# Fused attention and mixture kernel: the routing chain between two matmul stages rewritten, its first tile turned in two parts

**Profiler page.** How to read it: one execution, slowest core, us unless ns; L and a number is a source line. 1 busy time by engine, 2 the same in 40 slices (tenths; PEclk the granted TensorE clock), 3 DMA queues, 4 the chain that set the end, 5 groups by cost and what they waited for, 6 DMA issues and landing times.

```text
span 959.3 us, 14586 instructions
## 1 busy us (share of the span) xinstructions
PE 917.2 (96%) x4980; PEld 783.1 (82%) x4980; DVE 413.9 (43%) x687; ACT 345.6 (36%) x639; POOL 520.4 (54%) x259
## 2 busy tenths in 40 slices
PE   3999999999999999999999889999999999999995
PEld 2999999999788877777777768888888888888884
DVE  2999999999622232223222555222222222222221
ACT  2888888888522121112111302222222221112220
POOL 1667866765293000000039059897939398894653
PEclk8999999999999999999999889999999999999998
DMA  8657576555480010001040612654132325231683
GB/s 229 167 137 179 126 198 171 132 125 145 145 301 1 1 44 0 1 1 45 1 176 0 220 45 69 196 229 149 72 134 87 116 104 197 91 141 47 182 222 55
DMA packets 47624, 112.24 MB, mean 117 GB/s; under 512 B 6325, under 2 KB 6409, under 8 KB 47562
## 3 DMA queue, kind: packets, MB, share of 16 engines
q1 hardware_dynamic: 35338, 85.66, 29.1%
q0 software_dynamic: 6176, 14.43, 6.2%
q10 hardware_dynamic: 6048, 11.27, 3.1%
HBM read 68.69 MB, written 24.42 MB: 97 GB/s over the span
## 4 chain that ended last, share of the span: by engine, by line
PE 87%; DVE 7%; ACT 2%; issue 1%; DMA 1%; SPq 1%; POOLq 0%; ACTq 0%; DVEq 0%
PE PT L1275 6%; PE O L1289 6%; PE Y L1547 6%; PE Y L1549 6%; PE H L1526 6%; PE H L1528 6%; PE H L1527 6%; PE Y L1548 6%; PE HP L1366 5%; PE HP L1368 5%; PE HP L1367 5%; PE YP L1386 4%; PE YP L1388 4%; PE YP L1387 4%; PE SP L1264 3%; PE SP L1265 3%
## 5 line engine op out<-in xcount | busy, mean ns | idle before, releaser
L577 POOL TENSOR_TENSOR W<-RAW,NIL 128x2048 fp32r<-128x2048 f32 (+1 forms) x44 | 144.8, 3292 | 242.0 <-DMA RAW<-in_w_dram 241.9
L630 POOL TENSOR_TENSOR W<-RAW,W 128x2048 fp32r<-128x2048 f32 (+1 forms) x44 | 184.8, 4199 | 3.4
L1000 DVE TENSOR_TENSOR HP<-HP,SG 128x512 f32<-128x512 f32 x48 | 33.6, 699 | 166.5 <-ACT SG L806 166.5
L1547 PE MATMUL Y<-W,THH 128*128 x248 | 99.5, 401 | 2.0 <-DVE THL L1194 2.0
L915 DVE TENSOR_TENSOR PLO<-PT,PHI 128x512 fp32r<-128x512 f32 x144 | 98.0, 685 | 6.8 <-ACT PHI L764 4.5
L1526 PE MATMUL H<-W,TXH 128*128 x248 | 99.3, 400 | 0.4 <-DVE TXL L1188 0.4
L873 ACT ACTIVATE THH<-TH 128x512 fp32r<-128x512 f32 x62 | 33.7, 596 | 180.0 <-DVE STG L1199 161.6
L1549 PE MATMUL Y<-W,THL 128*128 x248 | 97.0, 391 | 0.0
L1528 PE MATMUL H<-W,TXL 128*128 x248 | 96.8, 390 | 0.0
L1527 PE MATMUL H<-W,TXH 128*128 x248 | 96.7, 390 | 0.0
L1548 PE MATMUL Y<-W,THH 128*128 x248 | 96.5, 389 | 0.0
(11 more groups left out here) (220 smaller groups left out, 1905.9 us busy)
## 6 DMA issues: line engine op xcount, KB each, us to landing
RAW<-in_w_dram SPq DMA_DIRECT2D x32, 1024.0 KB, 10.1
result_slots<-ZERO SPq DMA_DIRECT2D x1, 7936.0 KB
result_slots<-STG ACTq DMA_DIRECT2D x31, 256.0 KB
RAW<-in_w_in_dram SPq DMA_DIRECT2D x4, 1024.0 KB, 7.1
RAW<-in_w_out_dram SPq DMA_DIRECT2D x4, 1024.0 KB, 5.6
QF<-in_qt_dram SPq DMA_DIRECT2D x8, 384.0 KB, 5.3
KF<-in_kt_dram SPq DMA_DIRECT2D x8, 384.0 KB, 3.1
VF<-in_vt_dram SPq DMA_DIRECT2D x8, 384.0 KB, 5.3
```

The lines of the kernel that those rows point to most:

```text
L577: pool.tensor_tensor(out, src, nil.to_broadcast(shape), ALU.add).then_inc(done, 1)
L630: pool.tensor_tensor(W[:, bass.ds(part + WPART + off, size)], RAW[slot * 2 + which][:, bass.ds(off, size)], W[:, bass.ds(part + off, size) ...
L1547: pe.matmul(Y2[:, :], THH[:, c, :], wh, start=(c == 0), stop=False)
```

**Old kernel.**

| what | value |
|---|---|
| median of 3 runs | 961.54 us (961.39 to 962.83) |
| the profiled execution's own time | 961.1 us |
| span of the profile | 959.3 us |
| busy share of TensorE, VectorE, ScalarE, GpSimd | 96%, 43%, 36%, 54% |
| copy of the last logits (LG) starts | 539.69 us |
| index of all slots (IDX) written | 559.96 us |
| first expert matmul starts | 567.37 us |

**Reference program.**

```python
# layer 1: q, k, v 2 x 8 x 768 x 64; tokens see tokens of the same 6-bit bucket
# layer 2: x 1536 x 512, w_in 512 x 2048, w_out 2048 x 512
h = x @ w_in
x = (h * (1.0 / (1.0 + np.exp(-1.702 * h)))) @ w_out
# layer 3: N, D, E, F = 1536, 512, 8, 1024
logits = x @ w_gate
noise_scale = np.log1p(np.exp(x @ w_noise))
noisy_logits = logits + noise_scale * noise
top2 = np.argpartition(-noisy_logits, 2, axis=1)[:, :2]
top2_l = np.take_along_axis(noisy_logits, top2, axis=1)
top2_l = top2_l - top2_l.max(-1, keepdims=True)
top2_w = np.exp(top2_l)
top2_w /= top2_w.sum(-1, keepdims=True) + 1e-09
for e in range(E):
    for k in range(2):
        mask = top2[:, k] == e
        h = np.maximum(x[mask] @ w1[e], 0.0)
        out[mask] += top2_w[mask, k, None] * (h @ w2[e])
```

**Modification.** The splits of slot numbers into tile and place go through float32 rounding by a large constant (ROUND) and no longer through integers. The softplus guard is a maximum within the step that adds one. The one-hot rows OHP come from 12 `tensor_scalar` operations of 128 columns per choice in place of one `tensor_tensor` of 1536 columns. The product by PCOL moves to ScalarE. The table of which expert each tile has (STEPX, ENDS) is computed after IDX. Tile 0 is turned in two halves in two PSUM banks, and its matmuls start once the first half is split. The numbers of filler matmuls go from 18, 14, 14, 6 to 16, 10, 8, 3. The semaphores of the gathers are shared between tiles that share a buffer.

```diff
+    ROUND = 1.5 * 2.0 ** 30
+    NEXT = (P - 1) / 2.0
...
+        def first_x(k):
+            return (TX, Y2)[k][:, 0:DM // 2].rearrange("p (c n) -> p c n", n=P)
...
-            pool.iota(IOP[:, :], pattern=[[1, P]], base=0, channel_multiplier=0,
+            pool.iota(IOP[:, :], pattern=[[-1, P]], base=0, channel_multiplier=0,
-            pool.iota(IOS[:, :], pattern=[[1, SL]], base=0, channel_multiplier=0,
+            pool.iota(IOS[:, :], pattern=[[P, SL]], base=0, channel_multiplier=0,
-            pool.affine_select(out=TRI[:, :, :], in_=TRI[:, :, :], compare_op=ALU.is_ge, fill=0.0,
+            pool.affine_select(out=TRI[:, :, :], in_=TRI[:, :, :], compare_op=ALU.is_gt, fill=0.0,
...
+            for c in range(TOPK):
+                act.wait_ge(cols_ready, 2 * c + 1)
+                act.activation(MVI[:, 1, c, :, :], OHT[:, c, :, :], ACT.Copy, scale=PCOL[:, :]).then_inc(pcols_ready, 1)
+
+            def x_first():
+
+                act.wait_ge(tx_half, 1)
+                act.activation(TXH[:, 0:DC // 2, :], first_x(0), ACT.Copy).then_inc(xh_half, 1)
+                act.wait_ge(tx_ready, 1)
+                act.activation(TXH[:, DC // 2:DC, :], first_x(1), ACT.Copy).then_inc(xh_ready, 1)
 
...
+            then(dve.memset(MB[:, NT:NT + 1, :], 0.0))
             dve.scalar_tensor_tensor(out=RA[0][:, :, :], in0=xn, scalar=-1.0, in1=xn, op0=ALU.mult, op1=ALU.max)\
                .then_inc(abs_ready, 1)
-            then(dve.tensor_scalar(RA[4][:, :, :], xn, 0.0, None, ALU.max))
             dve.wait_ge(exp_ready, 1)
-            dve.tensor_scalar(RA[2][:, :, :], RA[1][:, :, :], 1.0, None, ALU.add).then_inc(one_plus, 1)
+            dve.tensor_scalar(RA[2][:, :, :], RA[1][:, :, :], 1.0, 1.0 + 2.0 ** -23, ALU.add, ALU.max).then_inc(one_plus, 1)
             dve.wait_ge(one_plus, 1)
             then(dve.tensor_scalar(RA[5][:, :, :], RA[2][:, :, :], -1.0, None, ALU.add))
-            then(dve.tensor_scalar(RA[6][:, :, :], RA[5][:, :, :], 0.0, None, ALU.is_equal))
-            then(dve.tensor_tensor(RA[7][:, :, :], RA[5][:, :, :], RA[6][:, :, :], ALU.add))
-            then(dve.reciprocal(RA[8][:, :, :], RA[7][:, :, :]))
+            then(dve.reciprocal(RA[8][:, :, :], RA[5][:, :, :]))
             then(dve.tensor_tensor(RA[9][:, :, :], RA[8][:, :, :], RA[1][:, :, :], ALU.mult))
             dve.wait_ge(ln_ready, 1)
-            then(dve.tensor_tensor(RA[10][:, :, :], RA[3][:, :, :], RA[6][:, :, :], ALU.add))
-            then(dve.tensor_tensor(RA[11][:, :, :], RA[10][:, :, :], RA[9][:, :, :], ALU.mult))
-            then(dve.tensor_tensor(RA[12][:, :, :], RA[11][:, :, :], RA[4][:, :, :], ALU.add))
+            then(dve.tensor_tensor(RA[11][:, :, :], RA[3][:, :, :], RA[9][:, :, :], ALU.mult))
+            then(dve.scalar_tensor_tensor(out=RA[12][:, :, :], in0=xn, scalar=0.0, in1=RA[11][:, :, :],
+                                          op0=ALU.max, op1=ALU.add))
             then(dve.tensor_tensor(RA[13][:, :, :], RA[12][:, :, :], NZ[:, :, :], ALU.mult))
             then(dve.tensor_tensor(RA[14][:, :, :], RA[13][:, :, :], xl, ALU.add))
 
                                           op0=ALU.mult, op1=ALU.add))
             pick(RA[16], RB[1], RA[7], RA[8], RB[5], RA[17])
             dve.tensor_tensor(RB[2][:, :], RB[1][:, :], RB[0][:, :], ALU.subtract).then_inc(gap_ready, 1)
-            then(dve.memset(MB[:, :, :], 0.0))
             dve.tensor_tensor(MB[:, 0:NT, :], RA[15][:, :, :], RA[17][:, :, :], ALU.add).then_inc(picks_ready, 1)
 
             dve.wait_ge(gap_exp, 1)
             then(dve.tensor_tensor(WT[:, 1, :], RB[3][:, :], WT[:, 0, :], ALU.mult))
 
             dve.wait_ge(ranks_ready, 1)
-            then(dve.tensor_scalar(RI[0][:, :], LP[:, NT * E:(NT + 1) * E], float(P - 1), None, ALU.add))
-            then(dve.tensor_scalar(RI[1][:, :], RI[0][:, :], P.bit_length() - 1, None, ALU.arith_shift_right))
-            then(dve.tensor_copy(RC[0][:, :], RI[1][:, :]))
-            then(dve.tensor_tensor(RT[:, :, :], TRI[:, :, :],
-                                   RC[0][:, :].rearrange("p (o e) -> p o e", o=1).to_broadcast([P, E, E]), ALU.mult))
-            then(dve.reduce_sum(RC[1][:, :], RT[:, :, :], AX))
-            then(dve.tensor_tensor(RC[2][:, :], RC[1][:, :], RC[0][:, :], ALU.subtract))
-
+            then(dve.tensor_scalar(RC[3][:, :], LP[:, NT * E:(NT + 1) * E], NEXT, ROUND, ALU.add, ALU.add))
             then(dve.scalar_tensor_tensor(
-                out=RA[18][:, :, :], in0=RC[2][:, :].rearrange("p (o e) -> p o e", o=1).to_broadcast([P, NT, E]),
-                scalar=float(P), in1=LP[:, 0:NT * E].rearrange("p (t e) -> p t e", e=E), op0=ALU.mult, op1=ALU.add))
+                out=RT[:, :, :], in0=RC[3][:, :].rearrange("p (o e) -> p o e", o=1).to_broadcast([P, E, E]),
+                scalar=-ROUND, in1=TRI[:, :, :], op0=ALU.add, op1=ALU.mult))
+            then(dve.reduce_sum(RC[2][:, :], RT[:, :, :], AX))
+            then(dve.tensor_tensor(RA[18][:, :, :], RC[2][:, :].rearrange("p (o e) -> p o e", o=1).to_broadcast([P, NT, E]),
+                                   LP[:, 0:NT * E].rearrange("p (t e) -> p t e", e=E), ALU.add))
             for c, picked in ((0, RA[15]), (1, RA[17])):
                 step_of = dve.tensor_tensor(RP2[:, c, :, :], RA[18][:, :, :], picked[:, :, :], ALU.mult)
                 step_of.then_inc(r_step, 1)
                 count[0] += 1
             dve.wait_ge(r_step, count[0])
             then(dve.reduce_sum(SF[:, :, :], RP2[:, :, :, :], AX))
-            then(dve.tensor_copy(SI[0][:, :, :], SF[:, :, :]))
-            then(dve.tensor_scalar(SI[1][:, :, :], SI[0][:, :, :], P - 1, None, ALU.bitwise_and))
-            then(dve.tensor_copy(PI[:, :, :], SI[1][:, :, :]))
+            then(dve.tensor_scalar(WR[0][:, :, :], SF[:, :, :], -NEXT, ROUND, ALU.add, ALU.add))
+            dve.scalar_tensor_tensor(out=WR[1][:, :, :], in0=WR[0][:, :, :], scalar=-ROUND, in1=SF[:, :, :],
+                                     op0=ALU.add, op1=ALU.subtract).then_inc(rows_ready, 1)
+            dve.wait_ge(rows_ready, 1)
 
             def spread(col, n):
                 return col.rearrange("p (t o) -> p t o", o=1).to_broadcast([P, NT, n])
 
-            iop = IOP[:, :].rearrange("p (o n) -> p o n", o=1).to_broadcast([P, NT, P])
             ios = IOS[:, :].rearrange("p (o n) -> p o n", o=1).to_broadcast([P, NT, SL])
             dve.wait_ge(y_stored, 16 * NBLK)
-            dve.tensor_tensor(OHP[:, 0, :, :], iop, spread(PI[:, 0, :], P), ALU.is_equal).then_inc(rows_ready, 1)
-            then(dve.tensor_scalar(SI[2][:, :, :], SI[0][:, :, :], SHIFT, None, ALU.arith_shift_right))
-            then(dve.tensor_copy(TI[:, :, :], SI[2][:, :, :]))
+            def rows(c):
+
+                for t in range(NT):
+                    last = dve.tensor_scalar(OHP[:, c, t, :], IOP[:, :], WR[1][:, c, t:t + 1], None, ALU.is_equal)
+                last.then_inc(rows_ready, 1)
+
+            rows(0)
+            then(dve.tensor_scalar(TI[:, :, :], WR[0][:, :, :], -ROUND, None, ALU.add))
             for c in range(TOPK):
-                then(dve.tensor_tensor(OHT[:, c, :, :], ios, spread(TI[:, c, :], SL), ALU.is_equal))
+                dve.tensor_tensor(OHT[:, c, :, :], ios, spread(TI[:, c, :], SL), ALU.is_equal).then_inc(cols_ready, 1)
+                dve.wait_ge(cols_ready, 2 * c + 1)
                 dve.tensor_tensor(MVI[:, 0, c, :, :], OHT[:, c, :, :], spread(TCOL[:, c, :], SL), ALU.mult)\
                    .then_inc(cols_ready, 1)
-                dve.tensor_scalar(MVI[:, 1, c, :, :], OHT[:, c, :, :], PCOL[:, :], None, ALU.mult).then_inc(cols_ready, 1)
                 if c == 0:
-                    dve.tensor_tensor(OHP[:, 1, :, :], iop, spread(PI[:, 1, :], P), ALU.is_equal).then_inc(rows_ready, 1)
-
+                    rows(1)
...
+            then(dve.tensor_scalar(RC[0][:, :], RC[3][:, :], -ROUND, 1.0 / P, ALU.add, ALU.mult))
+            then(dve.scalar_tensor_tensor(out=RC[1][:, :], in0=RC[2][:, :], scalar=1.0 / P, in1=RC[0][:, :],
+                                          op0=ALU.mult, op1=ALU.add))
+
+            dve.wait_ge(idx_psum, 1)
+            then(dve.tensor_copy(IXF[:, :], IPS[:, SL:2 * SL]))
+            dve.scalar_tensor_tensor(out=IDX[:, :], in0=IPS[:, 0:SL], scalar=float(P), in1=IXF[:, :],
+                                     op0=ALU.mult, op1=ALU.add).then_inc(idx_ready, 1)
...
-            dve.wait_ge(idx_psum, 1)
-            then(dve.tensor_copy(IXF[:, :], IPS[:, SL:2 * SL]))
-            dve.scalar_tensor_tensor(out=IDX[:, :], in0=IPS[:, 0:SL], scalar=float(P), in1=IXF[:, :],
-                                     op0=ALU.mult, op1=ALU.add).then_inc(idx_ready, 1)
...
-            x_part(0)
+            dve.wait_ge(xh_half, 1)
+            dve.tensor_tensor(TXL[:, 0:DC // 2, :], first_x(0), TXH[:, 0:DC // 2, :].bitcast(F32), ALU.subtract)\
+               .then_inc(xl_half, 1)
+            dve.wait_ge(xh_ready, 1)
```

(44 more changed lines are left out.)

**Effect.** New time over old: 1.0042, so close to no change.

The changed kernel takes 966.70 us (median of 11 runs, 964.48 to 967.75) against 962.28 us before (11 runs beside it, 960.77 to 963.50). The ratio is 1.0042, 95% interval 1.0031 to 1.0052: slower by 4.4 us.

What follows compares the result with a forecast made beforehand. One serial VectorE chain between the last logits and expert tile 0 was taken as the bound. Chain 2.9 us plus halved tile 0.8 gave 3.7, less some 1.6 for the clock: net about 2.1, so 959.4 us, range 957.5 to 961.3.

Steps and rivals of the forecast that it cites:

- Whatever ends the chain earlier moves the end one for one, unless TensorE then works more slowly.: Between last logits and expert tile 0, some fifty dependent VectorE steps bound the kernel; time saved there passes through fully.
- The sum of the chain: VectorE steps from the last logits to the index: savings of all rewritten or moved steps, 2.9 us together.
- The guard against zero: On the VectorE chain: loses three small steps of 0.2 to 0.3 us each, 0.8 us saved.
- the tile counts: On the VectorE chain: lose three small steps, 0.6 us saved.
- the split of positions: On the VectorE chain, positions into row and tile: loses two small steps, 0.4 us saved.
- the products moved to ScalarE: Two products by PCOL, 0.23 us each, run on ScalarE beside a VectorE product of 0.56: 0.4 us saved.
- The row comparisons: Two wide VectorE comparisons (1.76 and 1.67 us) each become twelve small ones of 0.12 us, saving 0.3 us twice.
- The 0.1 us for the index step: At the end of the chain: the index step no longer queues behind the routing table, 0.1 us saved.
- The gather and the halved tile: Before tile 0: with 8 fillers the first gather alone binds, so 2.9 us pass through; turning in halves saves 0.8 more.
- The clock: TensorE at tile 0: a gap of nearly 2 us, then about 3.3 us at low clock, some 1.6 us lost.
- The strongest way to the other side: Small comparisons cost 0.2 us each and low clock lasts tile 0's first 24 matmuls (4.6 us lost): 964.4 us.

**Why the prediction was wrong.**

The forecast was 959.4 us, a gain of 2.1; the kernel took 966.70 us, 4.4 slower than before. The main cause was priced at nothing in the sum: the change computes the routing table (four VectorE steps) behind the slot index, which the forecast counted as 0.1 us gained, and that pushed a maximum over 12 numbers, which stands ahead of tile 0's subtraction in VectorE's program, under GpSimd's weight split (two operations of 128x2048, called its parts here). It took 4.11 us instead of 0.17, until the split's first part ended, and TensorE stood idle for 4.3 us ahead of tile 0's first matmul: this is the hold-up. With the five steps that end in it moved behind tile 0's subtractions the changed kernel took 960.03 us; with only GpSimd's split held back until tile 0 was ready, 960.77 us; with the routing table put back alone, 960.56 us (kernel before beside them: 961.71, 961.71 and 962.25). With the routing table moved alone, the kernel before went from 962.25 to 968.97 us.

**"Whatever ends the chain earlier moves the end one for one, unless TensorE then works more slowly."** This is the step that failed. The chain was followed to the index, then to the gather, and what VectorE still has to do before tile 0 comes back to it was given no time. But its program has sixteen steps between the index and that subtraction, and the move of the table made them twenty. From the index to the maximum it was 4.8 us before and 6.0 after; from the index to the split 6.5 us in both. The trace of the kernel before had both halves of the answer. It showed the margin of 1.7 us, and it showed such holds, later, where they cost nothing (timeline of VectorE, kernel before):

```profile
578.31 0.15 DVE L1213 TENSOR_SCALAR BOUND<-ENDF 128x1 f32<-128x1 f32 x1
578.50 2.10 DVE L1214 TENSOR_SCALAR SB<-SB,BOUND 128x12 f32<-128x12 f32 x1
580.64 0.17 DVE L1215 TENSOR_TENSOR SB<-SB 128x12 f32<-128x12 f32 x1
580.85 4.48 DVE L1216 CAST SLOTS<-SB 128x12 int32<-128x12 f32 x1
```

Two steps on 12 numbers take 2.10 and 4.48 us, and end where the two parts of GpSimd's split end, as its timeline in the same kernel shows (576.96 + 3.61 = 580.57 and 580.64 + 4.65 = 585.29 us):

```profile
576.96 3.61 POOL L577 TENSOR_TENSOR W<-RAW,NIL 128x2048 fp32r<-128x2048 f32 x1
580.64 4.65 POOL L630 TENSOR_TENSOR W<-RAW,W 128x2048 fp32r<-128x2048 f32 x1
```

The Trainium skill, "SBUF — State Buffer", section "SBUF: two separate sides", states the rule: VectorE and GpSimd share a pair of SBUF ports under a lock and do not split its bandwidth. A GpSimd operation contends for it with a VectorE operation in a mode that uses both ports and, where the GpSimd operation reads SBUF, with one that has two SBUF inputs; whichever starts first keeps the pair for its whole instruction. The trace agrees on how long the hold lasts and on whom it strikes: the maximum, both inputs in SBUF, is held till the end of the split's first part (568.78 and 568.74 us), while tile 0's subtraction with one input in PSUM took 0.41 us in the midst of the second part (from 569.03 us). It does not agree on who was first: by the records the maximum started 0.45 us ahead of the split, and still it was the maximum that waited.

**The sum of the chain, 2.9 us.** The forecast added up what each rewritten step saves. Measured from the copy of the last logits to the start of the index step, the chain is 1.95 us shorter. The guard against zero, the tile counts, the split of positions and the products moved to ScalarE gave about what was forecast (0.9, 0.6, 0.4 and 0.4 us), and 0.2 us came unforecast between the marks of the picks and their ranks. The row comparisons, one wide step turned into twelve small ones, did not: 0.17 us each, 2.04 and 1.95 us for the two sets against 1.76 and 1.67 before, so 0.6 us lost where 0.6 was counted as gained. The estimate of 0.12 us came from a step three times as wide that took 0.23, and the cost hardly fell with the width. The 0.1 us for the index step no longer behind the routing table did not come: it starts 0.3 us after its matmuls in both.

**The gather and the halved tile.** Both terms held. With 8 filler matmuls in place of 14 (their results are not read, they only keep TensorE busy) TensorE waits for the gather (2.0 us in the changed kernel), and the earlier index passes through, with 0.3 us more: from the index to the transposes it was 5.2 us before and 4.9 after. From the transposes of tile 0 to the first expert matmul it was 2.4 us before and 1.7 with nothing held up: 0.7 against 0.8 forecast.

**The clock.** The forecast had a gap of nearly 2 us before the gather lands and tile 0 at the low clock behind it. The mechanism held: the gap was 2.0 us, and the granted clock went from full (563 to 564 us) to half (from 565 us) behind it, ahead of the hold-up. The size varied. The 1.6 us rested on 3.3 us at the low clock, which no row of the kernel before shows. With the five steps moved away from tile 0, six of its matmuls ran at 1.2 GHz, in 2.7 us, and that cost 1.3 us; with GpSimd held thirteen did, for 2.7 us lost; in the changed kernel twelve, for 2.5 us. Restoring all fillers on top of the changed kernel gave 966.65 us, no gain, since the hold-up leaves TensorE idle for 3.9 us behind them and the clock falls in that time. Restored with the hold-up away, they gave 959.93 us and tile 0 at full clock in the profile.

**The strongest way to the other side** was given as costly comparisons and a long low clock. Both came in part, 0.17 us a comparison and 2.5 us of clock, but without the hold-up they leave the kernel faster, as the 960.03 us show.

One remainder is open. In the profile after, the last tile's second half runs partly at half clock (granted 0.66 of full between 950 and 955 us), and this costs 1.6 us there. The chain that ended last:

```profile
949.32 0.34 issue
949.66 0.50 PE Y L1582
950.16 0.31 PE Y L1583
950.47 0.43 PE Y L1584
```

TensorE had been idle before it for about 3 us, waiting for the split of the last hidden rows, in both kernels; in the profile of before the clock stayed full. It was low in the profiles with the fillers restored, with the table moved alone and with GpSimd held, and full in the other three. The first two have the hold-up and the third does not, so it is not bound to the hold-up; what sets it was not tried. The changed kernel's runs lie in two groups, five from 964.5 to 965.4 us and six from 966.7 to 967.8. The median, 966.70 us, is the lowest of the upper group, so the 4.4 us stand for neither group: the lower one is about 2.6 us slower than before, the upper one about 5. The last tile's clock would fit as their cause, but it is not shown. The mean granted clock of whole runs does not bear it out (0.978 to 0.982 of full in the lower group, 0.980 to 0.985 in the upper), and stretches can be read in the profiled run alone.

**What to carry to other kernels.**

When work is reordered on VectorE, list what GpSimd does at that time, and look for VectorE steps with SBUF operands alone that stand in program order ahead of a step on the critical path: a step of 0.17 us can become one as long as the GpSimd operation beside it. Bookkeeping that nobody awaits belongs behind the critical step, not ahead of it; moved there, its two holds of 3.7 and 4.1 us cost nothing, as long as they end before the next tile's subtraction is due. Splitting one wide operation into twelve saves only if the cost per operation, 0.17 us here, is measured at the small size.

**What the hardware showed that was not expected.**

- By the records the hold began ahead of the GpSimd operation. The maximum started 0.45 us before the split, needs 0.17 us, and was still held to its end (4.11, 4.10 and 4.10 us in three kernels, with margins of 0.45, 0.46 and 0.46 us). With a margin of 1.7 us it ran free. While GpSimd was still at its fourth gather instruction and no split followed (GpSimd held), the same step took 0.17 us, so the gather alone does not do it. Spans on GpSimd are rough in the profile, so it stays open whether the hold is early or the record late. At the second part of the split it was not so: with the five steps moved behind the subtractions, a cast of 12 columns that starts with that part by the records (567.36 and 567.37 us) took 0.17 us.
- Steps of one column were not held: 0.15 us at 578.31 us in the kernel before, in the midst of the split that held the 12-column step behind it for 2.10 us.
- Twelve `tensor_scalar` operations of 128 columns (2.04 us) take longer than one `tensor_tensor` of 1536 columns (1.76 us).
